# VectorE's split of expert 1's weights: ahead of the expert tiles, or in three portions inside the first tile

**Profile.** The page is one execution under the profiler, slowest core; times in us unless marked ns, Lnnn a source line. Parts: engine busy times, 40 slices in busy tenths (PEclk is TensorE's granted clock), DMA queues, the critical chain, the costliest instruction groups (busy, mean ns, idle before and its releaser), DMA issues.

```text
span 532.6 us, 8688 instructions
## 1 busy us (share of the span) xinstructions
PE 473.0 (89%) x2858; PEld 419.9 (79%) x2859; DVE 279.2 (52%) x522; ACT 174.2 (33%) x320; POOL 79.0 (15%) x108
## 2 busy tenths in 40 slices
PE   4879999999899999999899998607999999999991
PEld 3769999999899997979888878405887887887871
DVE  6648643563754633635655635561556457467320
ACT  2221143132231122321233410502556556456320
POOL 2061020022020020040402002070010100110100
PEclk9897999999999999989999987756999999999997
DMA  9993511307232009310320061024754744710100
GB/s 155 274 179 61 90 55 51 44 16 149 94 40 90 1 26 398 141 45 5 131 80 10 0 238 45 1 74 130 267 176 148 256 162 130 271 44 22 42 30 29
DMA packets 75201, 55.95 MB, mean 105 GB/s; under 512 B 52242, under 2 KB 70702, under 8 KB 75168
## 3 DMA queue, kind: packets, MB, share of 16 engines
q1 hardware_dynamic: 70992, 47.41, 33.7%
q0 software_dynamic: 1728, 4.73, 2.4%
q10 hardware_dynamic: 2448, 3.36, 2.3%
HBM read 48.99 MB, written 7.10 MB: 105 GB/s over the span
## 4 chain that ended last, share of the span: by engine, by line
PE 75%; issue 9%; DVE 8%; ACT 3%; DMA 2%; POOL 2%; ACTq 0%; POOLq 0%; DVEq 0%
PE bank L1033 19%; PE bank L1035 17%; PE bank L1034 17%; PE bank L1101 3%; PE bank L1248 3%; PE bank L1179 3%; PE bank L1097 2%; PE bank L1175 2%; DMA sorted_rows<-vrow,idx_rows 2%; PE bank L1086 2%; PE bank L1070 2%; PE bank L1133 1%; PE bank L1050 1%; PE bank L1222 1%; ACT hc_hi L685 1%
## 5 line engine op out<-in xcount | busy, mean ns | idle before, releaser
L685 ACT ACTIVATE hc_hi<-bank 128x384 fp32r<-128x384 f32 x48 | 23.6, 492 | 103.0 <-PE bank L1035 102.9
L876 DVE SCALAR_TENSOR_TENSOR hc_lo<-bank,hc_hi 128x384 fp32r<-128x384 f32 x48 | 26.7, 557 | 56.8 <-ACT hc_hi L685 56.6
L1033 PE MATMUL bank<-hc_hi,wc_hi 128*128 128x384 f32 x144 | 50.6, 351 | 2.0 <-DVE hc_lo L876 1.2
L1033 PE MATMUL bank<-ut_hi,wc_hi 128*128 128x384 f32 x144 | 49.7, 345 | 2.2 <-DVE vt L885 2.2
L995 DVE TENSOR_TENSOR expert_parts<-raw_expert,expert_parts x72 | 45.4, 687 | 7.9 <-ACT expert_parts L735 7.9
L1035 PE MATMUL bank<-hc_hi,wc_lo 128*128 128x384 f32 x144 | 48.9, 339 | 0.0
L1034 PE MATMUL bank<-hc_lo,wc_hi 128*128 128x384 f32 x144 | 48.7, 338 | 0.0
L1035 PE MATMUL bank<-ut_hi,wc_lo 128*128 128x384 f32 x144 | 48.3, 335 | 0.0
L1034 PE MATMUL bank<-ut_lo,wc_hi 128*128 128x384 f32 x144 | 48.2, 335 | 0.0
L735 ACT CAST expert_parts<-raw_expert x72 | 39.2, 616 | 25.6 <-PE bank L1035 14.2
L1033 PE MATMUL bank<-expert_parts,hT_hi 128*128 (+1 forms) x120 | 44.7, 373 | 0.0
(11 more groups left out here) (184 smaller groups left out, 986.8 us busy)
## 6 DMA issues: line engine op xcount, KB each, us to landing
raw_expert<-in_moe_w SPq DMA_DIRECT2D x16, 1536.0 KB, 7.3
route_sb<-in_moe_w_ch SPq DMA_DIRECT2D x10, 576.0 KB, 5.3
raw_late<-in_moe_w_ch SPq DMA_DIRECT2D x6, 576.0 KB, 5.1
xg<-sorted_rows ACTq DMA_DIRECT2D x17, 193.0 KB, 2.5
ab<-in_alpha SPq DMA_DIRECT2D x12, 192.0 KB, 4.8
kb<-in_k SPq DMA_DIRECT2D x12, 192.0 KB, 4.8
qb<-in_q SPq DMA_DIRECT2D x12, 192.0 KB, 4.9
vb<-in_v SPq DMA_DIRECT2D x12, 192.0 KB, 3.9
```

What stands on the lines that cost most here:

```text
L685: a.activation(hc[0][:, s[3], :], src[:, 0:TW], ACT.Relu).then_inc(mix_hi, 1)
L876: ins = d.scalar_tensor_tensor(lo, src, 0.0, hi.bitcast(F32), ALU.max, ALU.subtract)
L1033: mm(dst, left[0], right[0], start=start, stop=False)
```

**Starting point.**

| | us |
|---|---|
| median of 3 runs | 532.39 |
| lowest and highest of them | 530.73 to 532.95 |
| span of the profiled execution | 532.6 |
| TensorE busy (matmul) | 473.0 |
| VectorE busy | 279.2 |
| ScalarE busy | 174.2 |
| GpSimd busy | 79.0 |

**Reference program.**

```python
for b in range(B):
    prev_e = -1
    for s in range(S):
        fresh_e = int(np.argmax(logits[b, s]))
        if s == 0 or local_gate[b, s] < 0.5:
            e = fresh_e
        else:
            e = prev_e if prev_e >= 0 else fresh_e
        prev_e = e
        ...
        h = np.maximum(x[b, s] @ w1[e], 0.0)
        out[b, s] = p[e] * (h @ w2[e])
```

**Modification.** VectorE's walk through the steps no longer subtracts for the twelve steps `("E", 1, c)`; expert 0's stay. Tile 0 of VectorE's program is written out: six pieces of expert 1 behind `transposed(0)`, then `hidden_T(0, 0)`, three pieces, `transposed(1)`, `hidden_T(0, 1)`, the last three pieces, and `finish`. The last piece raises `split_ok` as before. ScalarE's casts of expert 1 stay where they were, and the programs of TensorE, GpSimd and SP are the same.

```diff
--- before.py
+++ after.py
@@ -792,6 +792,14 @@
             dve.wait_ge(ident_ok, 2)
             d.tensor_copy(identr, ident[:]).then_inc(identr_ok, 1)
             his = [0]
+
+            def split_piece(e, c):
+                dve.wait_ge(e_hi, e * N_SPLIT + c + 1)
+                whole, hi, lo = weight_pieces(e, c)
+                ins = d.tensor_tensor(lo, whole, hi.bitcast(F32), ALU.subtract)
+                if c == N_SPLIT - 1:
+                    ins.then_inc(split_ok, 1)
+
             for s in steps:
                 kind = s[0]
                 if kind == "A":
@@ -843,13 +851,8 @@
                     if n == 1:
                         dve.wait_ge(in_wg, 32)
                         d.tensor_copy(wlb[:], wl[:].unsqueeze(2).broadcast_to([P, KD, E])).then_inc(wlb_ok, 1)
-                elif kind == "E":
-                    _, e, c = s
-                    dve.wait_ge(e_hi, e * N_SPLIT + c + 1)
-                    whole, hi, lo = weight_pieces(e, c)
-                    ins = d.tensor_tensor(lo, whole, hi.bitcast(F32), ALU.subtract)
-                    if c == N_SPLIT - 1:
-                        ins.then_inc(split_ok, 1)
+                elif kind == "E" and s[1] == 0:
+                    split_piece(*s[1:])
                 elif kind == "W2":
                     w = s[1]
                     dve.wait_ge(wc_hi, 2 * w + 2)
@@ -1010,8 +1013,20 @@
                 with dve.If(work == PLAIN):
                     tile(t, par, early=early)
 
+            def first_tile():
+                for c in range(0, 6):
+                    split_piece(1, c)
+                hidden_T(0, 0)
+                for c in range(6, 9):
+                    split_piece(1, c)
+                transposed(1)
+                hidden_T(0, 1)
+                for c in range(9, N_SPLIT):
+                    split_piece(1, c)
+                finish(0, 0, True)
+
             transposed(0)
-            tile(0, 0, early=True)
+            first_tile()
             dve.wait_ge(work_ok, 1)
             tile_by_plan(1, 1, early=True)
             tile_by_plan(2, 0)
```

**Forecast.** TensorE, busy 89%, was taken as the bound, with its 15.0 us stop before tile 0 removable: -6.7 + 0.14 = -6.6 us, span 532.6 to 526.0, median 525.8, range 524.2 to 527.9.

**After the run.** The kernel now needs 1.1% less time.

The changed kernel takes 525.65 us (median of 4 runs, 523.56 to 527.62), the kernel before 532.67 us (4 runs, 530.73 to 533.28). The ratio is 0.9887, with a 95% interval of 0.9849 to 0.9925: 1.1% faster, or 4.0 to 8.0 us; the two medians lie 7.0 us apart. The forecast was 525.8, range 524.2 to 527.9. A run more than 1.5% above the fastest of its kernel counts as slow and stays out of the ratios; among the kernels with a ratio here one run does, in the last experiment.

What follows compares the result with a forecast made beforehand.

Steps and rivals of the forecast that it cites:

- The stop and its cause: Ahead of tile 0, TensorE waits 15.0 us for gathered rows because VectorE's gapless run holds a GpSimd instruction.
- the third issue: GpSimd's last indirect DMA writing the last chunk's rows to `sorted_rows`; forecast to fall from 8.01 to 0.97 us.
- its neighbour: VectorE's split of expert 1 at its old place: twelve gapless pieces, 348.28 to 355.57, held to block GpSimd.
- The size of the landing: Start to landing of the last `sorted_rows` write: 3.0 us forecast for 9.71, bounds 2.8 to 3.7; gain 6.7 us.
- The pieces in the tile: Tile 0: first six hidden by 2.5 us, middle three cost 0.14 us, last three hidden by 0.4 us.
- Expert 3's load: SP's queue, behind `split_ok`: leaves 5.7 us later, lands at 390.0, wanted at 396.69, so hidden by 6.7 us.
- The clock: TensorE's clock rises 4.2 us after tile 0 begins in both kernels; term 0, bounds 0.5 us either way.
- pieces that follow each other without a gap never let it in: VectorE's split of expert 1: gapless pieces reading two SBUF tensors keep GpSimd's instruction from the SBUF access it needs.
- a hold that lasts to the end of the run: GpSimd's long instruction ends at 356.43, 0.86 us after VectorE's twelve pieces end, about an undisturbed issue's length.
- Not held by VectorE: Rival at the stop before tile 0: it stays and the pieces cost 0.14 us, giving 532.5 us; chance 0.06.
- Slower by a late expert 3: Rival at ScalarE's fourth-tile cast: expert 3's load lands up to 13.9 us late, giving 539.7 us; chance 0.02.
- A loss at `split_ok`: Head of tile 1: TensorE's wait for the last piece, forecast hidden by 0.4 us; a gap there would show error.

Runs made afterwards that it cites:

- the last experiment: The changed kernel with ten pieces ahead of hidden_T(0, 0), none in the middle and two behind hidden_T(0, 1): 525.51 us, ratio 0.9810 to the kernel before.
- the first two experiments: The changed kernel with twelve extra subtractions at the old place, 534.22 us; the same with their first input from PSUM, 527.25 us.

**Why the prediction was right.**

**The stop and its cause.** Right. The forecast named one instruction, the third issue, and its neighbour. Putting the neighbour back beside it restores 8.00 us, halving it gives 4.40, and a neighbour that reads PSUM gives 0.97.

**The size of the landing.** I took 3.0 us between bounds of 2.8 and 3.7; it took 3.27. From the start of the issue to tile 0 the gain is 6.34 us, not 6.7. The step that was a little off is that choice, by 0.27; the other 0.1 us lies between the landing and tile 0 (5.77 us where it was 5.67).

**The pieces in the tile.** The first six were covered with 2.73 us left (2.5 forecast). The three in the middle cost 0.12 us at TensorE's fifth pair (0.30 against 0.18), where 0.14 was forecast, and the kernel with ten and two shows that they are the cause. The last three ended at 367.21, 0.46 us ahead of tile 1 (0.4 forecast), and no gap of issue followed.

**Expert 3's load.** It left at 367.25, directly behind the last piece, and its second half at 373.59, which landed after 8.8 us, at 382.4. ScalarE's first cast of it is at 388.64. The margin is 6.2 us (6.7 forecast), so this rival never came near.

**The clock.** The granted clock rose near 359.85, 4.2 us after tile 0 began, as in the kernel before, and the term was 0. That was partly luck: in the kernel with only GpSimd's signal it rose some 1.3 us later. TensorE's windows after the change and in that kernel (busy and count of PE, PEld, DVE, ACT, POOL; then PEclk, DMA):

```profile
359.50:360.00 0.50, 0.50 (x3) 0.37 (x3) 0.00 (x0) 0.12 (x1) 0.00 (x0) 0.65 0.86 318
```

```profile
363.50:364.00 0.50, 0.50 (x3) 0.30 (x3) 0.00 (x0) 0.00 (x0) 0.00 (x0) 0.58 0.87 318
```

There tile 0 began at 358.45, the rise came 5.5 us later, and the tile took 12.34 us, not 11.90. The other traces fall into the same two groups. In seven of the fourteen, before and after the change among them, the rise comes 4.2 to 4.6 us after tile 0 begins and the tile takes 11.9 to 12.0 us; in six it comes 5.3 to 5.6 us after, and the tile takes 12.2 to 12.4 us. (The fourteenth is the kernel with all pieces at the end of the tile.) Both groups hold kernels with the pieces at the old place and kernels with them in the tile, so the change doesn't decide it. The term of 0.5 us either way was of the right size.

**What was wrong without harm.** First, "pieces that follow each other without a gap never let it in" is not the rule: with a met wait ahead of the run, the same gapless pieces let GpSimd in behind the first. The prediction's further step from this, a hold that lasts to the end of the run, was right for the run in question (8.01, 8.00 and 4.40 us), but it isn't what any two neighbouring pieces do. Second, I took the profiled span for its time and put the median 0.2 below it. In the runs here the time is 1.7 to 1.9 us above the span (526.3 for 524.6, 534.22 for 532.4), so the profiled execution of before, with its span of 532.6, took about 534.3 us by estimate, more than any of its four runs. Median against median this cancels. Third, the medians moved by 7.0 us where the sum was 6.6 and the two rows of the trace give 6.24. The 0.4 and 0.8 us more have no mechanism; they lie inside the interval and inside the spread ahead of the change, so that the time came within 0.15 us of the forecast is luck in part.

**The rivals.** "Not held by VectorE" is out by the first two experiments. "Slower by a late expert 3" is out by its margin. A loss at `split_ok` exists, 4.98 us, but only if the portions are placed to cause it.

**What to carry to other kernels.**

A cheap VectorE run can be the critical path of a kernel in which VectorE is half idle, if GpSimd has an indirect DMA to issue beside it. Look for one instruction of a group whose duration is far from the median (here 8005 ns against 970), and read what the other engine does between its start and its end; the hold ended with the other engine's run, or, where that engine had stopped or had one more wait ahead of the run, with its first instruction. Where the run can't be moved, trying a read from PSUM or one more wait ahead of it is worth a trace; where it is moved into a stage, compute for each portion which wait behind it would be late first.

**What the runs showed of the hardware that was not expected.**

- An indirect DMA issued by GpSimd is held by VectorE instructions with two SBUF inputs (8.00 us beside 7.29) and by SBUF to SBUF copies with one (4.80 beside 4.10), but not by ones that read PSUM and SBUF (0.97 beside 7.25). The issue ends 0.85 us after the run does. Another indirect DMA, the output scatter, was held too: 1.50 us beside two subtractions in the changed kernel, 0.98 in the kernel before.
- One met wait in VectorE's program ahead of the first of twelve pieces cuts the issue from 8.01 to 1.39 us without a visible change in the pieces' times. The same wait one piece later, or six, does nothing (8.01 each). Which part of the queue does this was not settled. An issue that starts clearly ahead of a long run has no measurement; the kernel meant for it, in which the pieces wait for the landing of the first scatter, gave no result.
- A signal that stands behind the DMA issues in GpSimd's program was given before the last of them started, so it didn't say that they had been put out: the pieces that waited for it began 0.13 us ahead of the third issue.
- With the same instructions ahead, the first of the three issues started from 340.28 to 345.87 us into the span, so differences of a few microseconds between single runs mean nothing for a change behind that point.
